# Fused attention and mixing: result emptied a slot earlier, weighted sums a slot later, values loaded behind queries and keys

### What does this kernel compute?

```
# q, k, v: (2, 8, 768, 64); n_sink 4, window 128
scores = 1/sqrt(64) * q @ k^T
keep = (key < n_sink) | ((row - key >= 0) & (row - key < window))
a = softmax(where(keep, scores, -1e9))      # divided by sum + 1e-9
x = a @ v                                   # to (2, 768, 512)
theta = x @ w_theta                         # 512 x 512
y = w_tok_r @ (x * cos(theta)) + w_tok_i @ (x * sin(theta))
u = x + y;  x2 = u + relu(u @ w_ch)
# then: real part of a 2-d Fourier transform of x2, layer norm,
# 512 -> 2048 -> 512 with relu, both residual
```

### Which lines change?

`round_x(d)` moves on ScalarE from slot d+5 to slot d+4; `weigh(d)` moves on TensorE from slot d+4 to slot d+5. SyncE issues the queries and keys of pair n+1 ahead of the values of pair n, and the sinks' values and the first two weight chunks go behind. GpSimd's `rest_x` stands ahead of `normalise_duo` in a slot and acts on duo sl-6 in place of sl-5, and `whole_x(0)` comes one slot earlier; VectorE's `invert` stands behind the second `mask_max`; the splitting of the two w_theta chunks moves from slots 4 to 6 to slots 9 to 11.

```diff
@@ -321,7 +321,8 @@
 
 
 
-        LAG_TURN, LAG_PV = 3, 4
+        LAG_TURN, LAG_PV = 3, 5
+        LAG_ROUND_X = 4
         WARM_UP = 7
         FIRST = 2
 
@@ -384,6 +385,10 @@
                 src = flat(chunks[c][1][0])
                 to = stage[c % 2] if c < first["mlp"] else stage_mlp[c % 2]
                 sp.dma_start(to[:, 0:src.shape[1]], src).then_inc(w_in[c % 2], 16)
+
+            def load_v(n):
+                b, p = n // NPAIR, n % NPAIR
+                sp.dma_start(v_sb[b][:, p], v[b, p]).then_inc(v_in[n], 16)
 
             def load_pair(n):
                 b, p = n // NPAIR, n % NPAIR
@@ -396,19 +401,22 @@
                                      kT[b, p][rows, a, t0 * KT:t1 * KT]).then_inc(done, 16)
                         sp.dma_start(q_in[rows, n, t0 * P:t1 * P],
                                      qT[b, p][rows, a, t0 * P:t1 * P]).then_inc(done, 16)
-                if n == 0:
-                    sp.dma_start(eye_f[:], eye).then_inc(eye_in, 16)
-                sp.dma_start(v_sb[b][:, p], v[b, p]).then_inc(v_in[n], 16)
 
             load_pair(0)
+            sp.dma_start(eye_f[:], eye).then_inc(eye_in, 16)
+            load_pair(1)
+            load_v(0)
             if n_sink:
                 sp.wait_ge(sink_zero, 1)
                 sp.dma_start(v_sink[0:4 * n_sk], v_sinks).then_inc(sink_in, 16)
-            load_pair(1)
+            load_pair(2)
+            load_v(1)
             load_chunk(0)
             load_chunk(1)
-            for n in range(2, PAIRS):
+            for n in range(3, PAIRS):
                 load_pair(n)
+                load_v(n - 1)
+            load_v(PAIRS - 1)
             for c in range(2, len(chunks)):
                 load_chunk(c)
             out_v = out.rearrange("b (m i two) e -> b two m i e", i=P, two=2)
@@ -504,12 +512,12 @@
                                         x_lo[b][:, :, cols].bitcast(F32), ALU.add).then_inc(xf_made, 1)
 
             for sl in range(DUOS + LAG_PV + 1):
+                if sl > LAG_PV:
+                    rest_x(sl - LAG_PV - 1)
                 if 1 <= sl <= DUOS:
                     normalise_duo(sl - 1)
-                if sl == DUOS + 1:
+                if sl == DUOS:
                     whole_x(0)
-                if sl > LAG_PV:
-                    rest_x(sl - LAG_PV - 1)
 
             whole_x(1)
             whole_x(2)
@@ -583,13 +591,13 @@
                 if sl == 1:
                     act.wait_ge(eye_in, 16)
                     nc.scalar.copy(eye_r[:], eye_f[:]).then_inc(eye_rounded, 1)
-                if sl in (4, 5):
-                    split_hi(act, first["theta"] + sl - 4)
-                if sl == DUOS + LAG_PV:
+                if sl in (9, 10):
+                    split_hi(act, first["theta"] + sl - 9)
+                if sl == DUOS + LAG_TURN:
                     act.wait_ge(normed, DUOS)
                     whole_turns(0)
-                if sl > LAG_PV:
-                    round_x(sl - LAG_PV - 1)
+                if 0 <= sl - LAG_ROUND_X < DUOS:
+                    round_x(sl - LAG_ROUND_X)
 
             act.wait_ge(pv, DUOS)
             for t in range(B * NS):
@@ -780,12 +788,12 @@
                     mask_max(2 * sl)
                 if 0 <= sl - LAG_TURN < DUOS:
                     unpack(sl - LAG_TURN)
+                if sl < DUOS:
+                    mask_max(2 * sl + 1)
                 if 1 <= sl <= DUOS:
                     invert(sl - 1)
-                if sl in (5, 6):
-                    split_lo(dve, first["theta"] + sl - 5)
-                if sl < DUOS:
-                    mask_max(2 * sl + 1)
+                if sl in (10, 11):
+                    split_lo(dve, first["theta"] + sl - 10)
                 if sl == DUOS + LAG_PV:
                     reduce(0)
```

### Where does the old version spend its time?

One profiled execution on the slowest core, in us unless ns is written; L12 is line 12 of the kernel. 1 busy time (PEld: TensorE's weight loads), 2 busy tenths in 40 slices (PEclk: granted clock), 3 DMA queues, 4 the chain that ended last, 5 costly groups with the idle time before them and its releaser, 6 DMA issues.

```text
span 641.7 us, 8950 instructions
## 1 busy us (share of the span) xinstructions
PE 580.9 (91%) x3551; PEld 490.6 (76%) x3551; DVE 299.3 (47%) x618; ACT 202.3 (32%) x457; POOL 196.3 (31%) x193
## 2 busy tenths in 40 slices
PE   5576656669999999999899999999999999999998
PEld 2454545558888888899898988888888888888886
DVE  4666566597755744459877941113211122211112
ACT  4456565455332522232423533332110112111110
POOL 7366667574324332206320545440000000000000
PEclk8879899989999999999899999999999999999999
DMA  7997000012110000203100233320100000100001
GB/s 157 272 230 214 2 2 2 2 55 93 57 59 1 2 0 2 83 10 121 34 1 1 73 125 99 99 66 1 66 1 0 1 0 1 66 0 1 0 1 65
DMA packets 10297, 33.11 MB, mean 52 GB/s; under 512 B 1408, under 2 KB 1792, under 8 KB 10240
## 3 DMA queue, kind: packets, MB, share of 16 engines
q1 hardware_dynamic: 10256, 32.54, 18.0%
HBM read 29.39 MB, written 3.15 MB: 51 GB/s over the span
## 4 chain that ended last, share of the span: by engine, by line
PE 77%; DVE 10%; ACT 6%; issue 3%; DMA 2%; SPq 1%; POOL 0%; POOLq 0%; DVEq 0%
PE banks L966 75%; ACT e_sb L558 3%; DVE x L760 2%; DMA q_in<-qT 1%; DVE e_sb L717 1%; ACT x_t L567 1%; DVE x L756 1%; ACT x_hi L564 1%; PE banks L1048 1%; DVE bn L870 1%; DMA stage_mlp<-w 1%; DVE fold_lo L831 1%; PE banks L1121 1%; SPq L395 1%; DVE x_lo L824 1%
## 5 line engine op out<-in xcount | busy, mean ns | idle before, releaser
L949 DVE SCALAR_TENSOR_TENSOR h_lo<-banks,h_hi 128x512 fp32r<-128x512 f32 x48 | 33.2, 692 | 199.8 <-ACT h_hi L690 199.8
L690 ACT ACTIVATE h_hi<-banks 128x512 fp32r<-128x512 f32 x48 | 28.7, 598 | 212.1 <-PE banks L966 212.1
L966 PE MATMUL banks<-w_hi,h_hi 128*128 128x512 f32 x192 | 75.7, 394 | 0.0
L966 PE MATMUL banks<-un_hi,w_hi 128*128 128x512 f32 x192 | 75.2, 392 | 0.4 <-DVE un_lo L901 0.4
L966 PE MATMUL banks<-un_lo,w_hi 128*128 128x512 f32 x192 | 75.0, 391 | 0.0
L966 PE MATMUL banks<-w_lo,h_hi 128*128 128x512 f32 x192 | 74.9, 390 | 0.0
L966 PE MATMUL banks<-un_hi,w_lo 128*128 128x512 f32 x192 | 74.8, 390 | 0.0
L966 PE MATMUL banks<-w_hi,h_lo 128*128 128x512 f32 x192 | 74.8, 390 | 0.0
L558 ACT ACTIVATE e_sb<-e_sb,negmax 128x260 f32<-128x260 f32 (+1 forms) x96 | 46.6, 486 | 51.6 <-DVE negmax L717 51.5
L303 POOL TENSOR_TENSOR w_lo<-stage_mlp,w_hi 128x512 fp32r<-128x512 f32 x32 | 41.1, 1310 | 61.3 <-ACT w_hi L289 61.3
L717 DVE CUSTOM_DVE_ANT_0 e_sb<-banks,mask 128x260 f32<-128x260 f32 (+1 forms) x96 | 35.0, 403 | 42.4 <-PE banks L966 42.4
(11 more groups left out here) (134 smaller groups left out, 1226.8 us busy)
## 6 DMA issues: line engine op xcount, KB each, us to landing
stage_mlp<-w SPq DMA_DIRECT2D x16, 512.0 KB, 3.5
v_sb<-v SPq DMA_DIRECT2D x8, 576.0 KB, 21.0
stage<-w_tok SPq DMA_DIRECT2D x6, 768.0 KB, 4.2
out<-u SPq DMA_DIRECT2D x12, 256.0 KB, 2.1
k_in<-kT SPq DMA_DIRECT2D x14, 198.0 KB, 16.6
q_in<-qT SPq DMA_DIRECT2D x14, 192.0 KB, 18.4
stage<-dft_s SPq DMA_DIRECT2D x3, 768.0 KB, 4.4
stage<-w_theta SPq DMA_DIRECT2D x2, 512.0 KB, 12.7
```

The source lines that it names most:

```text
L690: nc.scalar.activation(h_hi[:, g % 3], bank[UP_BANK[g % 3]][:], ACT.Relu).then_inc(hhi_done, 1)
L949: nc.vector.scalar_tensor_tensor(out=h_lo[:, g % 3], in0=bank[UP_BANK[g % 3]][:], scalar=0.0, in1=h_hi[:, g % 3].bitcast(F32), op0=ALU.max ...
L966: return pe.matmul(o, lhsT, rhs, start=start, stop=stop, skip_group_check=True)
```

### What were the times without the change?

| | |
|---|---|
| median of 3 executions | 645.95 us (644.71 to 651.19) |
| profiled execution, its own time | 643.43 us |
| its span | 641.7 us, mean granted clock 0.976 |
| TensorE matmul busy | 580.9 us (91%) |
| VectorE busy | 299.3 us (47%) |
| ScalarE busy | 202.3 us (32%) |
| GpSimd busy | 196.3 us (31%) |

### What was expected?

The prediction took a loop of waits in attention, 4.4 us a slot, as the bound. Gains of 18 us from slots and 3 from loads, less 1 at the end, made 20 us net: 626 us, range 618 to 638.

### Did it help?

Change in run time: -6.1%.

The changed kernel takes 606.77 us (median of 4 runs, 605.13 to 608.38) against 645.33 us of the kernel before in the same session: a ratio of 0.9393, 95% interval 0.9319 to 0.9468.

A forecast was written before the change was run, and what follows sets the result against it.

The forecast's parts named there:

- No engine is full, a loop of waits sets the slot: Attention: TensorE, ScalarE's exponentials and emptying of the result bank, then the next sums form a loop, 4.4 us a slot.
- The change cuts this loop because sums then wait for a copy made three slots before: Attention: weighted sums wait for a ScalarE copy made about three slots before, not the one just ended; loop cut.
- The prediction's rival: Attention: ScalarE's rounding waits for later-started sums; a loop as long as the old, 2 us at the end, about 648 us.
- Four engines with 2.6 to 3.0 us of work will not mesh perfectly, so 3.4 to 3.5 us a slot: Attention after the cut: four engines busy 2.6 to 3.0 us a slot mesh imperfectly, estimated 3.4 to 3.5 us a slot.
- 19 slots that gain 0.95 from 4.4: Attention's steady state: about 19 slots, 4.4 us each before, gain 0.95 us each, 18 us.
- Loads: 2.5 to 3 us: Ahead of the loop: second pair's queries come before values (576 KB) and sinks, 2.5 to 3 us at about 230 GB/s.
- One more slot costs 1 to 2 us at the end: After the last scores: one more slot of delay adds 1 to 2 us, two weighted sums following the angle product.
- Stages after attention don't change: Behind attention: the stages keep TensorE full and don't change; no gain or loss counted.

### Why was the prediction wrong: too small, and for an incomplete reason?

The forecast was 626 us (618 to 638), 20 us less than before; measured were 606.77 against 645.33, 38.6 less. What the change does: in attention each engine handled one duo (two tiles of 128 queries of a pair of heads) a slot, and the engines waited for each other in a ring, 4.4 us a slot in the steady part. The change opens the ring, and a slot then costs about what the busiest engine has to do.

**The main cause of the outcome.** Attention's slots fell from 4.61 us (mean of 21, duo 2 to duo 23) to 3.05, which is 32.7 of the 38.3 us between the two profiles; another 5.4 us were won up to the third duo. The short slots took three edits together, because three rings of nearly the same length lay on top of each other:

- TensorE's sums wait for ScalarE to empty the result bank; the emptying stands behind exponentials, and these wait for scores that stand behind the last sums. Moving the emptying a slot earlier opens it. With the sums moved later and the emptying along with them this ring stays, at 4.44 us a slot, 638.4 us.
- Sums wait for the transposed weights that VectorE copies out. Making the sums a slot later opens it. With only the emptying moved the slot is 4.0 us, 634.9 us; in the changed kernel with the sums put back, 627.7 us.
- ScalarE's second copy of the result waits for GpSimd's remainder, which stood behind the normalising. Putting the remainder first opens it. Sums and emptying moved without this gave 637.5 us, 4.4 us a slot; the changed kernel with this alone put back takes 633.4 us, 26.7 more.

All three alone give 611.5 us, 33.0 less than the kernel before. With any one ring closed the slots are 4 us or more, so the gains can't be added up ring by ring: putting back the sums (21.0 us) and GpSimd's order (26.7) costs more together than the whole change won. Not run were GpSimd's reordering alone in the kernel before and the changed kernel with only the emptying put back.

**Point by point.**

- *No engine is full, a loop of waits sets the slot.* Right.
- *The change cuts this loop because sums then wait for a copy made three slots before.* The reason was incomplete. Only one ring was looked at. The reordering on GpSimd, which the prediction never mentioned or priced, costs 26.7 us when it is put back, more than the sums (21.0) or any other part that was. The prediction's rival was yet another ring: ScalarE's rounding waiting for TensorE's later sums, ahead of the next exponentials. The changed kernel doesn't show it: ScalarE waits 1.6 us for the sums between 40 and 70 us. The ring that is there when GpSimd keeps its order (4.4 us a slot) also runs through ScalarE's emptying, but waits for GpSimd's remainder; neither the mechanism nor the rival named that.
- *Four engines with 2.6 to 3.0 us of work will not mesh perfectly, so 3.4 to 3.5 us a slot.* This is the step that failed by most: the allowance of 0.4 to 0.5 us a slot on top of the 3.0 us of work. The steady slot is 2.95 us, the mean of all 3.05. GpSimd is busy 19.77 and VectorE 19.54 of 20 us. Doubling one GpSimd operation of 0.73 us lengthened each steady slot by 0.76. The allowance had no row behind it; against the mean of 3.05, on 21 slots, it took away 21 x 0.4 = 8.4 us of the gain.
- *19 slots that gain 0.95 from 4.4.* That is 18 us, and 32.7 were measured on 21 slots from 4.61: beside the 8.4 us of the allowance, 4.4 us are the longer slots of the kernel before and 1.9 the two slots more. The early ones were longer than the steady 4.4, and the steady value was used for all: in the old kernel the slot from 25.85 to 31.60 us took 5.75 us, with 0.93 us of the split of w_theta standing on the chain, and the one from 36.33 to 42.11 took 5.8, with 3.17 us for TensorE work that took 1.76 at full clock; the granted clock was 0.66 between 30 and 40 us. After the change the clock is 1.00 there, with TensorE busy 8.86 of 10 us in place of 7.76. The two levels of the clock are 1.2 and 2.4 GHz; 0.66 means that part of the stretch ran at the lower. How many of the microseconds the clock brought wasn't separated from the rest.
- *Loads: 2.5 to 3 us.* With the old order in the changed kernel the third duo is 3.2 us later, the last one too, and the time 3.5 us longer (in another session, with intervals that overlap); in the kernel before, the new order alone made no difference (ratio 0.999). The size was about right, but it seems to be worth something only once the slots are short. The rest of the 5.4 us up to the third duo comes with the other edits: with the sums a slot later alone the third duo was 2.9 us earlier.
- *The splits of w_theta* weren't priced. With short slots they would come to data still under way, one wait of 6.3 us; placed as before they cost 4.9 us.
- *One more slot costs 1 to 2 us at the end.* It didn't: from the last weights to the first theta step it was 9.3 us and is 8.3, 1 us won where 1 was taken off.
- *Stages after attention don't change.* Right: the lead is 39.1 us at the first theta step and 38.3 at the end. But that TensorE is full there isn't so at their start: in the changed kernel it waits 5.8 us for the second tile's angles, and with these reduced ahead of the first tile's sines the time was 601.9 us, 4.9 less (in another session).

A natural doubt was whether VectorE and GpSimd, both nearly full, would slow each other. In the steady slots they don't: GpSimd's `p_sb` takes 1041 ns a piece between 78 and 115 us before and 1040 between 20 and 80 us after. The Trainium skill, page "SBUF — State Buffer", section "Who interferes with whom", says that a VectorE instruction with at most one SBUF input doesn't contend with GpSimd outside the two-port modes, while one with two SBUF inputs contends with a GpSimd instruction that reads SBUF. By that rule the masks and the copies out, which read PSUM and one SBUF mask, leave GpSimd alone, and the trace agrees. In two slots they do slow each other, and the trace agrees there too: VectorE's splits of w_theta (`wth_lo`) read two SBUF tiles, and beside them GpSimd's small `ps_sb` takes 1.09 and 1.10 us in place of 0.21, ending as the split ends (changed kernel: start us, us, instruction). These two slots take 3.55 and 4.13 us, the longest of the 21.

```profile
34.05 0.21 POOL L487 TENSOR_TENSOR ps_sb<-e_sb,rowinv 128x16 f32<-128x16 f32 x1
...
36.56 1.20 DVE L309 TENSOR_TENSOR wth_lo<-stage,wth_hi 128x1024 fp32r<-128x1024 f32 x1
...
36.73 1.09 POOL L487 TENSOR_TENSOR ps_sb<-e_sb,rowinv 128x8 f32<-128x8 f32 x1
```

Behind attention it agrees as well. VectorE's long `tok_lo` reads two SBUF tiles. It takes 2.85 us when it starts while GpSimd is making `x_f`, and 1.75 when GpSimd is idle at its start. GpSimd's `z_f` takes 2.66 us when it starts 1.5 us before the end of `tok_lo`, and 1.54 when it starts 0.4 before; both times it ends 1.1 us after `tok_lo` does.

```profile
89.94 3.05 POOL L511 TENSOR_TENSOR x_f<-x_hi,x_lo 128x512 f32<-128x512 f32 x2
...
91.77 2.85 DVE L309 TENSOR_TENSOR tok_lo<-stage,tok_hi 128x1536 fp32r<-128x1536 f32 x1
...
93.11 2.66 POOL L529 TENSOR_TENSOR z_f<-x_tok,sin_full 128x512 f32<-128x512 f32 x1
...
103.02 1.75 DVE L309 TENSOR_TENSOR tok_lo<-stage,tok_hi 128x1536 fp32r<-128x1536 f32 x1
...
104.36 1.54 POOL L529 TENSOR_TENSOR z_f<-x_tok,sin_full 128x512 f32<-128x512 f32 x1 [3.45 <-ACT sin_full L611]
```

### What carries over to other kernels?

The chain shows one ring of waits, and others of nearly the same length can lie right under it: before pricing a cut, walk each engine's program order around every buffer (who fills it, who frees it, what stands ahead of that) and read the new length from the longest ring left. Once no ring was left, the busiest engine's work per slot was the right estimate here (3.0 us read before, 2.95 measured in the steady part, 3.05 on average). This is one kernel; an allowance for imperfect meshing wants a row that carries it. A move on an engine that is idle a third of the time, here GpSimd's remainder, can decide what the edits that the change is named after are worth: without it the sums and the emptying together gave 8 us, with it 33.

### What did the runs show of the hardware that wasn't expected?

Four engines with separate programs ran at 95%, 98%, 85% and 99% busy (TensorE, VectorE, ScalarE, GpSimd, 40 to 60 us) and handed work to each other in every slot, with under 0.1 us a slot lost on GpSimd: steady slots of 2.95 us held 2.9 us of its work (19.77 of 20 us). TensorE's granted clock was 0.67 between 10 and 20 us and 0.66 between 30 and 40 us in the kernel before, where the engine was busy 3.67 and 7.76 of 10 us, and 0.92 and 1.00 after, at 8.04 and 8.86 busy; what it did before these stretches wasn't varied by itself. With the new order of loads alone the clock was 0.50 between 10 and 20 us, at 6.66 busy, so the busy time of a stretch doesn't by itself tell its clock here.
